# The experts' second product by quarters, seven products for eight, in a fused attention and mixture-of-experts kernel

### Which function is being tuned?

```python
def _moe2_ref(x, w_gate, w1, w2):            # x 3072x384, w1 8x384x1024, w2 8x1024x384
    logits = x @ w_gate
    logits = logits - logits.max()
    P = np.exp(logits)
    for _ in range(8):
        P /= P.sum(1, keepdims=True) + 1e-09
        P /= P.sum(0, keepdims=True) + 1e-09
        P *= N / E
    out = np.zeros((N, D), dtype=np.float32)
    for e in range(E):
        h = np.maximum(x @ w1[e], 0.0)
        ye = h @ w2[e]
        out += P[:, e:e + 1] * ye
    return out
```

### Which lines change?

The hidden features are paired (j and j + 4), and tokens (256 and 256) and output features (192 and 192) are halved, so that h and w2 are 2 x 2 quarters. The second product is computed in Strassen's scheme, in the form with seven products of quarters. ACT, DVE and POOL form the sums of quarters of h (S1 to S4) in f32 and split them in two f16 parts; POOL, ACT and DVE do so for w2 (T1 to T4), once an expert; DVE joins the seven products in f32, weights them and adds them to `out_sb`. The first product has four banks in place of two. The column sums of the balancing go from POOL to PE. The experts' loops are unrolled. The diff, cut to its core and with less indentation:

```diff
-    assert FT1 == SLOTS + 2 and DM == H * D and C == 128 and FT2 * DM == WE and WC * NBLK == 2 * WE
+    LATE = ITERS // 2 + 1
+    JQ = FT2 // 2
+    TH = TB // 2
+    DH = DM // 2
+    NOP = 7
+    A11, A12, A22, S1, S2, S3, S4 = range(NOP)
+    B11, B21, B22, T1, T2, T3, T4 = range(NOP)
+    W1N, W2N = 2 * WE, 2 * JQ * NOP * DH
+    TILES = [f for j in range(JQ) for f in (j, j + JQ)]
...
+stage = sb("stage", [128, WE], F32)
+t_sum = sb("t_sum", [128, NOP - 3, DH], F32)
+wop1 = sb("wop1", [128, W1N + W2N], F16)
+wop = [wop0, wop1]
+stage_first = wop1[:, 0:2 * WE].bitcast(F32)
+h32 = sb("h32", [128, 2, 2, TH], F32)
+s32 = sb("s32", [128, 2, NOP - 3, TH], F32)
+e1 = sb("e1", [128, 2, DH], F32)
+u2 = sb("u2", [128, 2, DH], F32)
+u3 = sb("u3", [128, 2, DH], F32)
+c32 = sb("c32", [128, 2, 2, DH], F32)
...
-pH = [pP, pZ]
-pY = [pA, pB, pC[0], pL]
+pH = [pP, pZ, *pM]
+pSum = pM[0]
+pD, pE = pC
...
+def w1_of(e, lo):
+    return wop[e % 2][:, lo * WE:(lo + 1) * WE]
+def w2_of(e, lo):
+    n_ = JQ * NOP * DH
+    return wop[e % 2][:, W1N + lo * n_:W1N + (lo + 1) * n_].rearrange("p (j o d) -> p j o d", j=JQ, o=NOP)
+def w2_staged(e):
+    return (stage if e else stage_first)[:, 0:WE].rearrange("p (f d) -> p f d", f=FT2)
+def w1_chunk(i):
+    return slice(i * WE // 2, (i + 1) * WE // 2)
+P1, P6, P7, P5, P2, P4, P3 = range(1, NOP + 1)
+def half_rows(n, half_, col):
+    return out_sb[:, SUB * n + 2 * half_:SUB * n + 2 * half_ + 2, col * DH:(col + 1) * DH]
+def pair_of(bank_):
+    return bank_[:, 0:2 * DH].rearrange("p (i d) -> p i d", i=2)
...
+    def first_product(e, n, blk):
+        x = [x2[:, n, a, :, :] for a in range(2)]
+        w = [w1_of(e, a).rearrange("p (k f) -> p k f", k=KD) for a in range(2)]
+        if n == 0:
+            pe.wait_ge(s_w1_lo, 2 * (e + 1))
+        for i, f in enumerate(TILES):
+            dst = pH[i % 4]
+            j = blk * JQ + (i - 4) // 2
+            if j >= 0:
+                pe.wait_ge(s_s_all if i % 2 else s_a11_hi, j + 1)
+            elif i >= 2:
+                pe.wait_ge(s_x2lo_ready, KD * NMB + 2)
+            if dst is pSum and 2 <= blk <= LATE:
+                pe.wait_ge(s_col_read, 2 * blk - 2)
+            for kd in range(KD):
+                three = passes(*[t_[:, kd, f * 128:(f + 1) * 128] for t_ in w], *[t_[:, kd, :] for t_ in x])
+                for m_, (a, b) in enumerate(three):
+                    ins = pe.matmul(dst[:, :], a, b, start=kd == 0 and m_ == 0, stop=kd == KD - 1 and m_ == 2)
+            ins.then_inc(s_h_done, 1)
+    def quarter(e, bank_, a_op, b_op, js, start, stop):
+        w = [w2_of(e, a) for a in range(2)]
+        for i in range(2):
+            for j in js:
+                three = passes(*[aop[:, a, a_op, j, 128 * i:128 * (i + 1)] for a in range(2)],
+                               *[t_[:, j, b_op, :] for t_ in w])
+                for m_, (a, b) in enumerate(three):
+                    ins = pe.matmul(bank_[:, i * DH:(i + 1) * DH], a, b, start=start and i == 0 and j == js[0] and m_ == 0,
+                                    stop=stop and i == 1 and j == js[-1] and m_ == 2)
+        return ins
+    def column_sums(it):
+        pe.wait_ge(s_col_part, it + 1)
+        pe.matmul(pSum[:, 0:NE], ones[:, :], col_part[:, :], start=True, stop=True).then_inc(s_col_sums, 1)
+    def second_product(e, n, blk):
+        every, most, last = range(JQ), range(JQ - 1), range(JQ - 1, JQ)
+        if n == 0:
+            pe.wait_ge(s_w2_lo, JQ * (e + 1))
+        if blk == 0:
+            pe.wait_ge(s_logits_out, 1)
+            pe.wait_ge(s_ones, 1)
+        pe.wait_ge(s_a11_lo, JQ * (blk + 1))
+        if blk:
+            pe.wait_ge(s_c11, blk)
+        quarter(e, pA, A11, B11, every, True, True).then_inc(s_ye_done, 1)
+        if 0 < blk < LATE:
+            column_sums(2 * blk - 2)
+        pe.wait_ge(s_s_lo, (JQ - 1) * (blk + 1))
+        if blk:
+            pe.wait_ge(s_c21, blk)
+        quarter(e, pB, S2, T2, most, True, False)
+        if blk:
+            pe.wait_ge(s_c12, blk)
+        quarter(e, pD, S3, T3, most, True, False)
+        if blk:
+            pe.wait_ge(s_u4, blk)
+        quarter(e, pE, S1, T1, most, True, False)
+        pe.wait_ge(s_s_lo_last, blk + 1)
+        quarter(e, pB, S2, T2, last, False, True).then_inc(s_ye_done, 1)
+        quarter(e, pD, S3, T3, last, False, True).then_inc(s_ye_done, 1)
+        quarter(e, pE, S1, T1, last, False, True).then_inc(s_ye_done, 1)
+        pe.wait_ge(s_e1, blk + 1)
+        quarter(e, pA, A12, B21, every, True, True).then_inc(s_ye_done, 1)
+        pe.wait_ge(s_u2, blk + 1)
+        quarter(e, pB, A22, T4, every, True, True).then_inc(s_ye_done, 1)
+        if 0 < blk < LATE:
+            column_sums(2 * blk - 1)
+        pe.wait_ge(s_u3, blk + 1)
+        quarter(e, pD, S4, B22, every, True, True).then_inc(s_ye_done, 1)
+    for e in range(NE):
+        for n in range(NBLK):
+            first_product(e, n, e * NBLK + n)
+            second_product(e, n, e * NBLK + n)
...
+    def weight_sums(e, j):
+        pool.wait_ge(s_w2_in, 16 * (e + 1))
+        if e or j:
+            pool.wait_ge(s_w2_lo, JQ * e + j)
+        b = [[w2_staged(e)[:, j + JQ * r, DH * c:DH * (c + 1)] for c in range(2)] for r in range(2)]
+        t_ = [t_sum[:, i, :] for i in range(NOP - 3)]
+        for i, (dst, plus, minus) in enumerate(((t_[0], b[0][1], b[0][0]), (t_[2], b[1][1], b[0][1]),
+                                                (t_[1], b[1][1], t_[0]), (t_[3], b[1][0], t_[1]))):
+            if i >= 2:
+                pool.wait_ge(s_t_sum, 4 * (JQ * e + j) + i - 1 if i == 2 else 4 * (JQ * e + j) + 3)
+            nc.gpsimd.tensor_tensor(dst, plus, minus, ALU.subtract).then_inc(s_t_sum, 1)
...
-    for it in range(ITERS):
-        pool.wait_ge(s_col_part, it + 1)
-        nc.gpsimd.partition_all_reduce(col_sums[:, :], col_part[:, :], 128, RADD).then_inc(s_col_sums, 1)
-    pool.wait_ge(s_pscl, 1)
-    for n in range(LATE):
+    def low_sums(blk, j):
+        g = blk * JQ + j
+        pool.wait_ge(s_s_hi, g + 1)
+        nc.gpsimd.tensor_tensor(aop[:, 1, S1:, j, :], s32[:, g % 2, :, :], aop[:, 0, S1:, j, :],
+                                ALU.subtract).then_inc(s_s_lo, 1)
+    def scale_first(n):
+        if n == 0:
+            pool.wait_ge(s_pscl, 1)
         rows = slice(SUB * n, SUB * n + SUB)
         nc.gpsimd.tensor_tensor(out_sb[:, rows, :], out_sb[:, rows, :],
                                 pscl[:, rows, 0:1].to_broadcast([128, SUB, DM]), ALU.mult).then_inc(s_scaled, 1)
+    for blk in range(NE * NBLK):
+        e, n = divmod(blk, NBLK)
+        for j in range(JQ - 1):
+            low_sums(blk, j)
+        if e + 1 < NE and n >= 2:
+            weight_sums(e + 1, n - 2)
+        for m_ in range(2 * (blk - LATE), 2 * (blk - LATE) + 2):
+            if 0 <= m_ < LATE:
+                scale_first(m_)
...
+    def high_w2(e, j):
+        act.wait_ge(s_w2_in, 16 * (e + 1))
+        src, dst = w2_staged(e), w2_of(e, 0)
+        nc.scalar.activation(dst[:, j, B11, :], src[:, j, 0:DH], ACT.Copy, scale=SE2)
+        nc.scalar.activation(dst[:, j, B21:B22 + 1, :], src[:, j + JQ, :].rearrange("p (c d) -> p c d", c=2),
+                             ACT.Copy, scale=SE2)
+        act.wait_ge(s_t_sum, (NOP - 3) * (JQ * e + j + 1))
+        nc.scalar.activation(dst[:, j, T1:, :], t_sum[:, :, :], ACT.Copy, scale=SE2).then_inc(s_w2_hi, 1)
...
+    def high_first(j):
+        act.wait_ge(s_h_done, 2 * j + 1)
+        if j >= 2:
+            act.wait_ge(s_s_all, j - 1)
+        src = pH[2 * j % 4]
+        nc.scalar.activation(h32[:, j % 2, :, :], src[:, :].rearrange("p (i t) -> p i t", i=2), ACT.Relu)
+        nc.scalar.activation(aop[:, 0, A11, j % JQ, :], src[:, 0:TH], ACT.Relu).then_inc(s_a11_hi, 1)
+    def high_second(j):
+        act.wait_ge(s_h_done, 2 * j + 2)
+        nc.scalar.activation(aop[:, 0, A12:A22 + 1, j % JQ, :],
+                             pH[(2 * j + 1) % 4][:, :].rearrange("p (i t) -> p i t", i=2),
+                             ACT.Relu).then_inc(s_a2_hi, 1)
+    def high_sums(j):
+        act.wait_ge(s_s_all, j + 1)
+        nc.scalar.activation(aop[:, 0, S1:, j % JQ, :], s32[:, j % 2, :, :], ACT.Copy).then_inc(s_s_hi, 1)
+    for blk in range(NE * NBLK):
+        e, n = divmod(blk, NBLK)
+        for j in range(JQ):
+            high_first(blk * JQ + j)
+            if j:
+                high_sums(blk * JQ + j - 1)
+            high_second(blk * JQ + j)
+        high_sums(blk * JQ + JQ - 1)
+        act.wait_ge(s_ye_done, NOP * blk + P1)
+        if blk:
+            act.wait_ge(s_c11, blk)
+        nc.scalar.activation(e1[:, :, :], pair_of(pA), ACT.Copy).then_inc(s_e1, 1)
+        if e + 1 < NE:
+            if n < 2:
+                high_w1(e + 1, n)
+            else:
+                high_w2(e + 1, n - 2)
...
+    def low_w2(e, j):
+        dve.wait_ge(s_w2_hi, JQ * e + j + 1)
+        src, dst, hi = w2_staged(e), w2_of(e, 1), w2_of(e, 0)
```

(189 more changed lines are left out.)

98 lines of the change are left out of this document (32 added, 66 removed).

### What does the profiler show before the change?

The page is one execution under the profiler, slowest core; times in us unless marked ns, Lnnn a source line. Parts: engine busy times, 40 slices in busy tenths (PEclk is TensorE's granted clock), DMA queues, the critical chain, the costliest instruction groups (busy, mean ns, idle before and its releaser), DMA issues.

```text
span 2339.6 us, 49562 instructions
## 1 busy us (share of the span) xinstructions
PE 2236.6 (96%) x21222; PEld 1400.1 (60%) x21222; DVE 995.1 (43%) x1693; ACT 715.4 (31%) x1388; POOL 365.1 (16%) x375
## 2 busy tenths in 40 slices
PE   4699999999999999999999999999999999999999
PEld 3577777777777865555555555555555555555555
DVE  7766666666666344433222223332222233332222
ACT  3555555555555431111111111111111111111111
POOL 6344344334443210100000000000000000000000
PEclk9799999999999999999999999999999999999999
DMA  3200111101100210010010010001001000000000
GB/s 97 79 17 15 23 23 22 23 16 23 22 16 6 109 56 0 0 54 0 0 54 0 0 54 0 0 5 49 0 0 54 0 0 0 0 0 0 27 27 27
DMA packets 92631, 52.46 MB, mean 22 GB/s; under 512 B 75696, under 2 KB 89008, under 8 KB 92112
## 3 DMA queue, kind: packets, MB, share of 16 engines
q1 hardware_dynamic: 89632, 44.14, 6.6%
q10 hardware_dynamic: 2864, 6.30, 0.7%
HBM read 45.72 MB, written 4.72 MB: 22 GB/s over the span
## 4 chain that ended last, share of the span: by engine, by line
PE 86%; DVE 7%; ACT 3%; issue 2%; POOL 1%; DMA 0%; DVEq 0%; SPq 0%; POOLq 0%
PE pC L692 16%; PE pP L679 16%; PE pZ L679 16%; PE pA L692 8%; PE pB L692 8%; PE pM L595 7%; PE pM L609 6%; PE pC L425 2%; PE pP L441 2%; PE pP L456 1%; DVE ad L1098 1%; DVE IP L1111 1%; PE pZ L460 1%; PE pB L555 1%; ACT kqh L859 1%
## 5 line engine op out<-in xcount | busy, mean ns | idle before, releaser
L1007 ACT ACTIVATE h<-pP 128x512 f16<-128x512 f32 x192 | 114.6, 597 | 952.6 <-PE pP L679 952.6
L679 PE MATMUL pP<-x,wf 128*128 x1728 | 404.3, 379 | 0.6 <-DVEq L1250 0.6
L679 PE MATMUL pZ<-x,wf 128*128 x1728 | 404.3, 379 | 0.0
L692 PE MATMUL pC<-wf,h 128*128 128x384 f16 x2304 | 382.2, 326 | 0.0
L692 PEld LDWEIGHTS pC<-wf,h 128*128 128x128 f16 x2304 | 225.4, 98 | 149.0
L679 PEld LDWEIGHTS pZ<-x,wf 128*128 128x128 f16 x1728 | 169.1, 98 | 203.9
L679 PEld LDWEIGHTS pP<-x,wf 128*128 128x128 f16 x1728 | 169.1, 98 | 199.3 <-issue 0.7
L1294 DVE SCALAR_TENSOR_TENSOR h<-pP,h 128x512 f16<-128x512 f32 x192 | 132.8, 692 | 262.5 <-ACT h L1007 262.5
L1294 DVE SCALAR_TENSOR_TENSOR h<-pZ,h 128x512 f16<-128x512 f32 x192 | 132.8, 692 | 240.1 <-ACT h L1007 240.1
L595 PE MATMUL pM<-x,wf 128*128 128x256 f16 x1728 | 222.4, 275 | 6.4 <-DVE g L1172 5.5
L609 PE MATMUL pM<-h,wf 128*128 128x256 f16 x1728 | 226.5, 283 | 0.0
(11 more groups left out here) (180 smaller groups left out, 2326.5 us busy)
## 6 DMA issues: line engine op xcount, KB each, us to landing
stage<-in_moe_w SPq DMA_DIRECT2D x16, 1536.0 KB, 10.1
k_in<-in_k SPq DMA_DIRECT2D x24, 192.0 KB, 3.6
x<-in_q SPq DMA_DIRECT2D x24, 192.0 KB, 3.6
v_in<-in_v SPq DMA_DIRECT2D x24, 192.0 KB, 3.1
out<-out_sb SPq DMA_DIRECT2D x5, 768.0 KB, 3.5
x<-in_moe_w_in ACTq DMA_DIRECT2D x1, 3072.0 KB, 10.9
x<-in_moe_w_out ACTq DMA_DIRECT2D x1, 3072.0 KB, 12.7
out<-out_sb SPq DMA_DIRECT2D x1, 576.0 KB, 3.0
```

The costliest lines, as they stand in the source:

```text
L679: ins = pe.matmul(pH[f % 2][:, :], a, m, start=kd == 0 and i == 0, stop=kd == KD - 1 and i == 2)
L692: ins = pe.matmul(dst[:, 0:DM], a, m, start=f == 0 and i == 0, stop=f == FT2 - 1 and i == 2)
L1007: nc.scalar.activation(hbuf[:, 0, f, :], pH[f % 2][:, :], ACT.Relu).then_inc(s_hh_ready, 1)
```

### How fast was the old version?

| | |
|---|---|
| time, median of 3 runs | 2342.02 us (2339.27 to 2342.1) |
| the profiled execution: its own time | 2341.36 us |
| the profiled execution: its span in the trace | 2339.6 us |
| PE busy, matmuls | 2236.6 us (96%), 21222 |
| PE weight loads (PEld) | 1400.1 us (60%) |
| DVE, ACT, POOL (GpSimd) busy | 995.1 (43%), 715.4 (31%), 365.1 us (16%) |
| granted PE clock, mean | 0.985 of full speed, "9" in all but the second of 40 slices (there 7) |
| DVE busy, in tenths, by 40 slices of the span | 7766666666666344433222223332222233332222 |
| chain that ended last, by line | L679 (first product) 32%, L692 (second product) 32% |

### Did it help?

New time over old: 0.9852, so faster.

The kernel after takes 2306.31 us (median of 4 runs, 2304.86 to 2306.64), the kernel before beside it 2340.64: a ratio of 0.9852, 95% interval 0.9835 to 0.9869. In the traces the span falls from 2339.6 to 2304.5 us, by 35.1.

The account below looks back on a forecast made before the run. The prediction took TensorE to bound the expert stage. Its terms, -83 (columns) + 29 (wait for sums) + 8 (balancing) + 1 (end) = -45 us, gave 2297 us, likely between 2268 and 2318.

Parts of the forecast that it names:

- end: At the kernel's end: two more short DVE instructions, 1 us more.
- The columns: Second product on PE: 168 matmuls of 192 columns at 82.5 ns, loads hidden; 13.9 us for 15.6, 83 us less over 48 blocks.
- The wait for the sums: Second partial product in each block: PE waits 0.6 us for the third pair's low sums from POOL, 29 us in all.
- The balancing: First expert: balancing, about 4 us of DVE twice a block, delays the sums, 8 us more.
- The strongest way to slower: Each block: chain ACT, DVE, ACT, POOL 2 us later than counted, PE waits 2.6 us; 2394 us; slower by over 0.2%: 0.06.

### Why the kernel after is faster by 34 us, and where the forecast of 45 was off

The main cause of the gain is the eighth of the second product's columns that is gone, at nearly the same price per column (0.430 ns in matmuls of 192 columns, 0.423 in those of 384): the second product took 15.60 us a block and takes 13.86 (168 matmuls at 82.5 ns), 83.5 us over the 48 blocks (one block: 512 tokens through one expert). More than half of it is given back. The account, in the spans of the traces:

| term | forecast | measured |
|---|---|---|
| second product, an eighth fewer columns | -83 | -83.5 |
| PE waits for POOL's sums, 48 blocks | +29 | +32 (30.07 - 29.40 = 0.67 a block) |
| balancing in the first expert (blocks 0 to 4 over the steady block, clock apart) | +8 | +4.9, of which 3.6 is its arithmetic |
| handover from the MLP to the experts | 0 | +10.4 |
| end | +1 | +1.2 |
| sum | -45 | -35.0 (spans: -35.1; medians: -34.3) |

**The columns: right.** The forecast took the price of 192 columns from the slope between 384 and 512 and judged the weight load hidden from a stream of 8-column matmuls. Both held: the kernel before with its matmuls cut in two halves took 12.5 us more, 0.24 us a steady block, and not the 150 of a price set by the 98 ns that a load shows as busy. In the kernel after, 24 matmuls of 192 columns take 1.98 us.

**The wait for the sums: right in place and size.** The forecast had the third pair's low sums ready 18.1 us into the block and PE wanting them at 17.5. In the trace the block starts at 1698.84; PE would go on at 17.36 (1714.22 + 1.98), POOL ends at 17.96 (1716.80) and PE resumes at 18.02. That it is this wait alone in the steady block is shown by moving the one subtraction to DVE: the steady block fell from 30.07 to 29.40 us, and the whole kernel to 2283.2. The fit is in part luck. The forecast missed that DVE's subtraction of two SBUF arrays goes slower beside POOL (0.94 us for 0.42), but it had allowed about as much for pauses between DVE's instructions: 2.3 us for the four, measured 2.34 (1711.16 to 1713.50).

**The handover: left out.** This is the term that the forecast had wrong: it looked at the blocks and put the start of the experts at nothing, with the first expert's weight preparation as shadow work. It isn't: the sums of quarters for the second weights make a loop POOL, ACT, DVE of 5.1 us a part, four in a row (POOL starts them at 834.21, 839.31 and 844.41), and DVE's queue holds them ahead of the last low part of the MLP's output `x`, which PE needs for the last logits. PE stood 10.2 us, the experts started 8.7 us later than before, and the first nine matmuls, at a granted clock of 0.53, cost 1.7 us more: 10.4 together. Behind this lay a second stall of about the same size: POOL needs 13.8 us around the all-reduce of the logits' maximum, with weight sums ahead of it in its queue, before it can subtract for the first block. With half of these weights prepared later, the kernel took 2306.3 us, no change: the experts started 10.6 us earlier and their first block grew by 9.4; with POOL's subtractions of the first block on DVE as well, 2294.8. So the cause is shown, and also that removing one of two stalls that overlap gains nothing. The forecast came out within its range all the same, as this term is small beside the range and the balancing, put 3 us too high, took off a part of it.

**The balancing: right in kind, too large.** Blocks 1 to 4 take 4.2 us in all over the steady block, and block 0 some 0.7 beside its slow start. With the balancing's arithmetic left out, the kernel took 2302.7 us, 3.6 less; what it left of the 4.9 (0.17 us in each of blocks 1 to 4 and 0.5 in block 0) has no cause shown.

**The strongest way to slower: its condition did not occur, and it was priced too low.** The forecast gave 2394 us if POOL's sums came 2 us later. With POOL's subtraction for the third pair done twice in each block, a delay of 2.26 us, the kernel took 2483 us: behind a wait of 2.76 us the granted clock fell to its lower level for about 3 us in nearly every block, 1.65 us a block more, a cost that the forecast did not have.

With all three losses mended (weights later, the third pair's and the first block's subtractions on DVE, the first expert's scaling off POOL) the kernel took 2265.0 us, ratio 0.9675 to the kernel before. Its steady block is 29.40 us, 15.54 for the first product and 13.86 for the second, so PE does not wait in it. Left are the balancing and some 0.7 us in each of blocks 8 to 10.

### What carries over to other kernels?

When work moves from a saturated TensorE to the other engines, price each block's chain to the first matmul that needs its result, and put the last link on the engine that does it fastest and not on the idlest one. Price the first pass apart: preparation that is hidden in the steady state can stand ahead of something urgent in an in-order queue when the pipeline starts. When mending one stall gains nothing, look for a second that lay under it before giving the first up.

### What did the runs show of the hardware?

- With POOL's subtraction done twice, a wait of 2.76 us on PE in each steady block cost another 1.65 us by a lower granted clock (in one such block 1.00 for the first 1.0 us, 0.50 for the next 2.6, and 1.00 again from 4.6 us on), in nearly every block; three blocks took 1.65 us less, and one of them, looked at closely, kept 1.00 behind the same wait. In the kernel after, a wait of 0.66 us in each block cost nothing beyond itself. But waits of 0.94 and 0.60 us ahead of the experts were followed by a granted clock of 0.61 for 4.2 us in the kernel before with its matmuls halved, and by 1.00 in the kernel before itself.
- DVE's operations on 256 elements with both inputs in SBUF take longer beside POOL's: 0.42 us alone, 0.94 at the median in the kernel after, where POOL subtracts 1024 elements at a time, and up to 2.97 beside multiplications of 1536, while DVE's operation with one input in PSUM kept its 0.42 (L1479, 1711.16, beside POOL's 1710.64 to 1712.76). The Trainium skill, page "SBUF — State Buffer", section "Who interferes with whom", says that a DVE instruction with two SBUF inputs contends with a GpSimd instruction that reads SBUF, and that one with at most one SBUF input, outside the 2-port perf modes, doesn't. The trace agrees in both.
- POOL's all-reduce of one column shows 0.38 us as busy, but with its input ready 5.7 us pass from the POOL work before it to its start and 7.3 us from its end to POOL's next instruction (kernel with the weights split later); in the kernel before the latter are 8.5 us.
